# Three pieces of GpSimd's work around windowed attention move between engines

### What is the reference?

```python
block, window = (32, 16)
nb = S // block                                              # 768 // 32 = 24
k_sum = k.reshape(B, H, nb, block, D).max(axis=3)
v_sum = v.reshape(B, H, nb, block, D).mean(axis=3)           # the block means
...
a = np.exp(scores_all)
a = a / (np.sum(a, axis=-1, keepdims=True) + 1e-09)
v_all = np.concatenate([v, v_sum], axis=2)
attn = np.matmul(a, v_all)
...
h = x @ w_in                                                 # x is attn with heads side by side: 1536 x 512; w_in 512 x 1024
```

### Which lines change?

ScalarE writes the later part of the spread means of pairs 2 and 3 (both heads, sub-blocks 4 to 11) and the whole of the second head's for pairs 6 and 7. GpSimd makes only the high part of the last chunk of `W_in`, and VectorE subtracts it to get the low part, ahead of its three chunks of `W_out`. Of the widest level of the sums of v for blocks 64 to 127 of the first set, VectorE adds one half and GpSimd the other.

```diff
+        BY_ACT = [(n, FIRST, h) for n in (2, 3) for h in range(2)] + [(n, 0, 1) for n in (6, 7)]
...
             def block_means(c, half=0):
                 if c == 0:
+                    pool.wait_ge(vblocks_loaded[0], 32)
+                    x, w = vblocks[P // 2:P, 0, :], BLOCK * D // 4
+                    pool.tensor_tensor(x[:, w:2 * w], x[:, w:2 * w], x[:, 3 * w:4 * w], ALU.add).then_inc(vsum_step, 1)
+                    vsteps[0] += 1
+                    pool.wait_ge(vsum_step, vsteps[0])
                     pool.wait_ge(wide_levels_added, 1)
...
+                if i == KD - 1:
+                    pool.tensor_copy(win_hi[:, i, :], win_raw[:, i, :]).then_inc(win_hi_done, 1)
+                    return
                 split(win_raw[:, i, :], win_hi[:, i, :], win_lo[:, i, :], win_hi_done, win_split, i)
...
                 for h in range(2):
+                    if (n, j0, h) in BY_ACT:
+                        continue
...
-            finish_win(3)
+            split_win(3)
             split_wout(0)
...
             pool.wait_ge(q_in_psum, PAIRS)
+            pool.wait_ge(win_split, KD)
...
+            def spread_means(n, j0, h):          # ScalarE
+                s, c, i = n % VS, n // (HPM // 2), (2 * n + h) % HPM
+                act.wait_ge(vmean_ready, n + 1 if n < 4 else n // 2 + 3)
+                act.wait_ge(v_loaded[s], v_landed(n))
+                act.activation(vw[LOCAL:KEYS, s, h, j0:SUBS, 0:D],
+                               vmean[i * QUAD:i * QUAD + NB, c, None, :].broadcast_to([NB, SUBS - j0, D]),
+                               ACT.Copy).then_inc(means_spread_by_act, 1)
...
+                if t in (2, 3) and (n, FIRST, t - 2) in BY_ACT:
+                    spread_means(n, FIRST, t - 2)
+                if t == 2 and (n, 0, 1) in BY_ACT:
+                    spread_means(n, 0, 1)
...
             def add_wide_level(c, rows, loaded):
                 dve.wait_ge(vblocks_loaded[c], loaded)
-                x, width = vblocks[rows, c, :], BLOCK * D // 2
-                dve.tensor_tensor(x[:, 0:width], x[:, 0:width], x[:, width:2 * width], ALU.add).then_inc(wide_levels_added, 1)
+                x, w = vblocks[rows, c, :], BLOCK * D // 4
+                dve.tensor_tensor(x[:, 0:w], x[:, 0:w], x[:, 2 * w:3 * w], ALU.add).then_inc(wide_levels_added, 1)
+
+            def win_low(i):
+                dve.wait_ge(win_hi_done, i + 1)
+                dve.tensor_tensor(win_lo[:, i, :], win_raw[:, i, :], win_hi[:, i, :].bitcast(F32),
+                                  ALU.subtract).then_inc(win_split, 1)
...
                 if u == UNITS:
+                    win_low(KD - 1)
                     for i in range(1, KF // 2):
                         wout_low(i)
```

More of the change, by code:

```diff
@@ L255, in fused_layers_kernel @@
         v_loaded = [sem("v_loaded0"), sem("v_loaded1"), sem("v_loaded2")]
-        halo_filled, means_spread = sem("halo_filled"), sem("means_spread")
+        halo_filled, means_spread, means_spread_by_act = sem("halo_filled"), sem("means_spread"), sem("means_spread_by_act")
         win_loaded = [sem(f"win_loaded{i}") for i in range(KD)]
@@ L368, in fused_layers_kernel, with spread_by_pool @@
         WIN_BEHIND = {4: (0,), 6: (1,), 7: (2, 3)}
+        BY_ACT = [(n, FIRST, h) for n in (2, 3) for h in range(2)] + [(n, 0, 1) for n in (6, 7)]
+        def spread_by_pool(n, j0):
+            parts = [(i, j) for i in range(n + 1) for j in ((0, FIRST) if i < PARTED else (0,)) if (i, j) <= (n, j0)]
+            return sum((i, j, h) not in BY_ACT for i, j in parts for h in range(2))
         def runs_of(x, step, count, length):
@@ L1587, in attend @@
                     pe.wait_ge(halo_filled, n + 2 if n else 1)
-                    pe.wait_ge(means_spread, 2 * n + 2 * PARTED + 2 if n >= PARTED else 4 * n + 2)
+                    pe.wait_ge(means_spread, spread_by_pool(n, 0))
+                    if (n, 0, 1) in BY_ACT:
+                        pe.wait_ge(means_spread_by_act, BY_ACT.index((n, 0, 1)) + 1)
                 if n == 0 and 2 * t == FIRST:
@@ L1591, in attend @@
                 if n < PARTED and 2 * t == FIRST:
-                    pe.wait_ge(means_spread, 4 * n + 4)
+                    if (n, FIRST, 1) in BY_ACT:
+                        pe.wait_ge(means_spread_by_act, BY_ACT.index((n, FIRST, 1)) + 1)
+                    else:
+                        pe.wait_ge(means_spread, spread_by_pool(n, FIRST))
                 if u % TG == 0 and w >= 1:
```

### What did one profiled run look like?

One profiled execution on the slowest core, in us unless ns is written; L12 is line 12 of the kernel. 1 busy time (PEld: TensorE's weight loads), 2 busy tenths in 40 slices (PEclk: granted clock), 3 DMA queues, 4 the chain that ended last, 5 costly groups with the idle time before them and its releaser, 6 DMA issues.

```text
span 485.6 us, 8440 instructions
## 1 busy us (share of the span) xinstructions
PE 474.5 (98%) x3120; PEld 411.2 (85%) x3120; DVE 334.7 (69%) x712; ACT 283.8 (58%) x512; POOL 227.6 (47%) x225
## 2 busy tenths in 40 slices
PE   8999999899999999999999999999999999999997
PEld 7666666687998799999998998988988989988985
DVE  3688777868885777555696778777765776676460
ACT  3788787448865775267673565456546555345432
POOL 3799979994826605960062694144212432240000
PEclk9999999999999999999999999999999999999999
DMA  9999997000000022000221212212125212210003
GB/s 206 196 205 195 235 200 248 1 1 0 2 0 1 1 87 89 2 0 1 82 93 56 74 45 86 86 45 63 68 87 180 81 45 86 88 43 18 26 1 130
DMA packets 52092, 38.29 MB, mean 79 GB/s; under 512 B 34140, under 2 KB 44380, under 8 KB 51548
## 3 DMA queue, kind: packets, MB, share of 16 engines
q1 hardware_dynamic: 52052, 37.76, 29.7%
HBM read 34.60 MB, written 3.15 MB: 78 GB/s over the span
## 4 chain that ended last, share of the span: by engine, by line
PE 84%; POOL 5%; DVE 3%; DMA 2%; SPq 2%; ACT 2%; issue 1%; POOLq 0%; ACTq 0%; DVEq 0%
PE bank L1740 9%; PE bank L1739 9%; PE bank L1738 9%; PE bank L1722 8%; PE bank L1723 8%; PE bank L1721 8%; PE bank L1693 4%; PE bank L1695 4%; PE bank L1694 4%; PE bank L1511 2%; PE bank L1513 2%; PE bank L1512 2%; PE bank L1772 2%; PE bank L1679 2%; PE bank L1774 2%; PE bank L1773 2%
## 5 line engine op out<-in xcount | busy, mean ns | idle before, releaser
L685 POOL TENSOR_TENSOR wraw<-wraw 128x256 f32<-128x256 f32 x64 | 76.2, 1191 | 140.7 <-DMA wraw<-in_w_in 136.7
L1740 PE MATMUL bank<-vhi,g_lo 128*128 128x512 f32 x192 | 76.1, 396 | 0.0
L1723 PE MATMUL bank<-yhi,wlo 128*128 128x384 f32 x224 | 74.9, 334 | 0.0
L1738 PE MATMUL bank<-vhi,g_hi 128*128 128x512 f32 x192 | 74.6, 389 | 0.0
L1739 PE MATMUL bank<-vlo,g_hi 128*128 128x512 f32 x180 | 71.0, 394 | 0.0
L1722 PE MATMUL bank<-ylo,whi 128*128 128x384 f32 x210 | 70.6, 336 | 0.0
L1721 PE MATMUL bank<-yhi,whi 128*128 128x384 f32 x210 | 70.1, 334 | 0.0
L1342 DVE TENSOR_TENSOR wlo<-wraw,whi 128x896 fp32r<-128x896 f32 x30 | 40.3, 1378 | 11.3 <-ACT whi L938 11.2
L1693 PE MATMUL bank<-lnt_hi,wout_hi 128*128 128x384 f32 x128 | 45.7, 357 | 0.4 <-DVE lnt_lo L1286 0.3
L1695 PE MATMUL bank<-lnt_lo,wout_hi 128*128 128x384 f32 x128 | 43.1, 337 | 0.0
L1694 PE MATMUL bank<-lnt_hi,wout_lo 128*128 128x384 f32 x128 | 42.9, 335 | 0.0
(11 more groups left out here) (206 smaller groups left out, 1122.1 us busy)
## 6 DMA issues: line engine op xcount, KB each, us to landing
wraw<-in_w_in SPq DMA_DIRECT2D x32, 256.0 KB, 3.0
vraw<-in_w_out SPq DMA_DIRECT2D x15, 512.0 KB, 3.5
vblocks<-in_v SPq DMA_DIRECT2D x15, 256.0 KB, 5.3
kraw<-in_k SPq DMA_DIRECT2D x16, 192.0 KB, 6.6
qraw<-in_q SPq DMA_DIRECT2D x16, 192.0 KB, 4.8
out<-osb SPq DMA_DIRECT2D x12, 256.0 KB, 2.1
vw<-in_v SPq DMA_DIRECT2D x7, 384.0 KB, 6.9
win_raw<-in_w_in SPq DMA_DIRECT2D x4, 512.0 KB, 4.9
```

What stands on the lines that cost most here:

```text
L685: pool.tensor_tensor(w[:, :, dst, :], w[:, :, x, :], w[:, :, y, :], ALU.subtract).then_inc(w2in_sums, 1)
L1723: last = pe.matmul(dst, wlo[s][:, i, wb, :], yhi[b][:, yb, i, :], start=False, stop=(i == KH - 1), skip_group_check=True)
L1738: pe.matmul(dst, g_hi[:, n % GSLOTS, cols], vhi[s][:, odd, :], start=first, stop=False)
L1740: last = pe.matmul(dst, g_lo[:, n % GSLOTS, cols], vhi[s][:, odd, :], start=False, stop=final)
```

### How fast was the old version?

| | |
|---|---|
| time, median of 3 runs | 486.3 us (485.91 to 486.35) |
| the profiled execution's own time | 487.43 us |
| its span | 485.6 us |
| TensorE busy (matmul) | 474.5 us, 98% |
| VectorE busy | 334.7 us, 69% |
| ScalarE busy | 283.8 us, 58% |
| GpSimd busy | 227.6 us, 47% |
| granted TensorE clock | 1.00 throughout |

### What happened to the run time?

About level: a run takes 0.19% more time than it did.

The changed kernel took 487.06 us (median of 22 runs, 486.19 to 487.94) against 486.16 us of the kernel before (22 runs, 485.06 to 486.86): a ratio of 1.0019, with a 95% interval of 1.0013 to 1.0025. It is 0.9 us slower. Forecast was 484.4 us.

A forecast was written before the change was run, and what follows sets the result against it. TensorE, busy 98% of the span, bounds the kernel. A product beginning 1.4 to 2.8 us earlier, shorter waits for means and perhaps 0.3 us of new waits sum to about 2 us gained: 484.4 us, range 483.2 to 486.0.

The forecast's parts named there:

- TensorE waits 1.6 us for the spread means and 1.4 us for the low part.: Attention stage up to the first row products: GpSimd makes TensorE wait 1.6 us (means) and 1.4 us (W_in's low part).
- Five small copies more on ScalarE cost perhaps 0.3 us.: Attention stage: the spread copies moved to ScalarE, counted as five, bring perhaps 0.3 us of new waits.
- The low part is ready at 86.8 to 88.2.: Before the first row products: VectorE finishes W_in's last low part then, so TensorE's instruction begins 1.4 to 2.8 us earlier.
- The allowance of 1.3 to 2.8 us: End of the attention stage: time allowed for VectorE's low part after GpSimd's last high part, due near 85.4.
- The rival that was named: Attention stage: ScalarE stands still for means or a late load before its exponentials; 488.3 us; slower by over 0.2%: 0.07.
- The rival's other half: VectorE's extra subtraction pushes its W_out parts into the normalisation that TensorE needs; within the rival's 2 us lost, 488.3 us.
- The shift should last to the end.: Behind the first row products TensorE hardly waits, so its 1.4 to 2.8 us earlier start should last.

### Why was the prediction wrong?

**The main cause.** Two of the three moves cost about half a microsecond each, and the waits for GpSimd that they take away are mostly not there. Set against a second trace of the kernel before, instruction by instruction, TensorE in the change falls back by 0.52 us in the stretch in which the six copies stand on ScalarE (from 30 us on), and by 0.39 us at the end of that stretch, at the first product that takes the last chunk of `W_in`, whose low part VectorE now makes. That is 0.91 us, and 0.9 us were measured. The same two places in the traces of the kernels that were run (us by which TensorE falls back against the second trace of before):

| kernel | stretch of the copies | last chunk of `W_in` |
|---|---|---|
| the change | 0.52 | 0.39 |
| the change, low part made before GpSimd goes on to W_out | 0.44 | 0.40 |
| ScalarE's copies alone, put into the kernel before | 0.77 | 0.00 |
| the change without ScalarE's copies, low part made before W_out | -0.03 | 0.41 |
| the change without ScalarE's copies | -0.07 | 2.46 |
| the kernel before with 2.4 us less of sums on GpSimd | -0.05 | 0.00 |

The times bear out the cost of the copies: with the low part made before W_out, the kernel took 486.0 us without them (ratio to before 0.9997, 0.9981 to 1.0013) and 487.06 us with them (1.0015, 1.0004 to 1.0025). When each copy was made twice and nothing else was changed, the time rose by 6.0 us, to 493.04 us, and in its trace TensorE lost 3.94 us at the six places for 4.2 us more of ScalarE. The copies alone, put into the kernel before without the rest of the change, took 486.30 us (1.0008, 0.9997 to 1.0018): the same direction, but not clear by itself. The 0.4 us of the low part rest on the traces: the kernel that has it and no copies was level with before, in an interval that leaves room for 0.4 us.

**"TensorE waits 1.6 us for the spread means and 1.4 us for the low part."** This was the step that failed first. It holds for the one profiled execution that it was read from. There a transfer of v landed late and GpSimd's last sums began at 65.26 us; in a second trace of the same kernel they began at 63.80, TensorE waited 0.4 us for the means, and its product did not wait for the low part. With 2.4 us taken off GpSimd's sums in that stretch, and nothing added, the kernel stayed at 485.83 us against 485.95 (ratio 1.0003, 0.9991 to 1.0015). GpSimd was busy without a gap there, but it was not what TensorE waited for. A sign was in the numbers given: the profiled execution took 487.43 us, 1.1 us more than the median of the timed ones.

**"Five small copies more on ScalarE cost perhaps 0.3 us."** They are six, and the term was too small. The prediction gives no working for it. ScalarE was busy 75 to 85% of each 10 us, but that share is an average; the copies stand in the units in which ScalarE also makes `xt_hi` and the copies of the turned probabilities, and these hold VectorE and TensorE within the same unit. Against the second trace of before, the trace of the change shows TensorE falling back by 0.24, 0.18, 0.29 and 0.31 us at pairs 2 and 3 and by 0.36, 0.12 and 0.47 us at pairs 6 and 7: 1.97 us, for 4.2 us of copies. Steps back of 0.60, 0.14 and 0.54 us around 48 and 56 us, where waits fall away, make up 1.28 us of it, and smaller steps 0.17 us: 0.52 us are left. Of the steps back only the 0.54 us is a wait for means; the profile names no releaser for the other wait. So a part of the gain that the prediction put on shorter waits for means does exist, and is smaller than what it is paid with.

**"The low part is ready at 86.8 to 88.2."** It was ready at 89.51, and this step failed too. The allowance of 1.3 to 2.8 us for VectorE's subtraction was near for the instruction (1.22 us in the change), but it was counted from the end of GpSimd's high part, forecast at 85.4 and in fact at 84.69 us. VectorE comes to it in its own order, behind the last `xt_lo` of the attention, at 88.29. In the second trace of the kernel before, GpSimd had the low part ready at 88.14 and TensorE took it at 88.24 without a wait; in the change VectorE has it ready at 89.51 and TensorE takes it at 89.56, of which 0.93 us is how late TensorE was already and 0.39 us is new. So the move cost 0.4 us where it was to give back 1.4 to 2.8 us. Where TensorE and VectorE come earlier, the low part meets GpSimd's W_out: with ScalarE's copies left out, it took 3.26 us, TensorE waited 2.29 us, its clock fell to 0.50 for a while, and the kernel took 489.33 us. Letting GpSimd wait for the low part brought this back to 486.0 us. So the second part of the change has a further cost of its own that the first part hides: the change is not the sum of its parts, and taking out ScalarE's copies alone makes it worse.

**The rival that was named**, ScalarE standing still ahead of its exponentials, priced at 488.3 us, went in the right direction; slower by over 0.2% had a chance of 0.07. It was to happen through waits of ScalarE for means or loads. It happened without any such wait, by the length of the copies alone. The rival's other half, VectorE's parts of W_out pushed into the normalisation, cost nothing that the traces show: behind the first row products TensorE falls back no further.

**"The shift should last to the end."** This held: behind the first row products (from 100 us) the lateness against the second trace of before stays the same to the last TensorE instruction, within 0.05 us in every trace.

**The halved level of the sums of v** gained nothing. VectorE's row and GpSimd's, from the timeline of the change:

```profile
18.62 1.27 POOL L587 TENSOR_TENSOR vblocks<-vblocks 64x512 f32<-64x512 f32 x1
...
19.14 1.30 DVE L1221 TENSOR_TENSOR vblocks<-vblocks 64x512 f32<-64x512 f32 x1
```

Half the level took VectorE 1.30 us beside GpSimd, the whole of it 1.22 us alone before. TensorE's wait behind it went from 0.48 to 0.56 us. That is all that the traces show of this part; in times the 0.08 us cannot be seen.

### What carries over to other kernels?

Before a wait of one profiled execution is priced, look whether that execution's own time is typical of the timed ones, and if waits end with a transfer's landing, take a second trace: here 3.0 us of waits were 0.4 us in the next one. Work moved to an engine is to be placed in its order within one unit of the loop: when the engine comes to it, what stands right behind it, and who waits for that; the engine's busy share says little. Here VectorE came to the low part 3.6 us after its input was ready. And when two engines' elementwise work moves to the same stretch, look at what the relieved engine does next, because it may hold up the one that took over.

### What did the runs show that was not expected?

A subtraction of two SBUF operands on VectorE, 128 x 1024, took 1.22 us with GpSimd standing still and 3.26 us when it started 0.20 us after a like subtraction on GpSimd; it ended 1.08 us after GpSimd's (86.52 + 2.38 = 88.90, and 86.72 + 3.26 = 89.98). That is one behind the other, not both at a lower rate, and GpSimd's 2.38 us were no longer than its usual 2.37. The Trainium skill, SBUF — State Buffer, section "Who interferes with whom", says that a VectorE instruction with two SBUF inputs contends with a GpSimd instruction that reads SBUF, that the shared ports are an exclusive lock, and that the order of issue decides which of the two blocks. The traces agree, at both places where it can be seen: at 18.62 us GpSimd began 0.52 us ahead, and VectorE ended 0.55 us after it (19.89 and 20.44).

A wait of 2.29 us, after which TensorE worked again, was followed by a granted clock of 0.50 between 91 and 94 us and cost 1.5 us on top; the wait of 1.39 us in the first trace of before was followed by no fall. The length of the wait alone does not decide this. With the copies doubled, these are TensorE's waits at pairs 6 and 7, and the stretch from 79 to 82 us, in which the 0.50 is the granted clock:

```profile
78.04 0.45 PE L1647 MATMUL bank<-vw,pt 120*64 120x65 f32 x8 [1.14 <-POOL vw L638]
89.21 0.45 PE L1647 MATMUL bank<-vw,pt 120*64 120x65 f32 x8 [1.17 <-ACT vw L872]
```

```profile
79.00:82.00 3.00, 3.00 (x24) 2.34 (x24) 1.74 (x6) 1.99 (x6) 2.92 (x2) 0.50 0.73 269
```

After 1.14 us the granted clock fell to 0.50 and TensorE lost 1.37 us more; after 1.17 us it stayed at 1.00. (For the first wait the profile names GpSimd's copy of pair 7's halo, which the product of pair 6 does not wait for; ScalarE's copy ended at 77.78, 0.26 us before the product, as at pair 7.) A wait that grows may thus cost more than itself, and these runs do not show when.

The first 24 transposes took 1.53 to 1.68 us in five traces, 2.07 and 2.08 us in two, 2.46 us in one, and 2.66 us in the trace of the change, with nothing different in TensorE's program up to there:

```profile
5.23 2.66 PE L1564 MATMUL bank<-ident,kraw 128*64 128x128 f32 x24
```

In the trace of the change most pairs of them start 0.21 us after the last pair, in the first trace of before 0.11 us from the third pair on. That the transposes begin at one of TensorE's two rates and end at the other is likely from this pace, but it is not shown: the profile gives the granted clock as 1.00 there. It puts single executions up to 1.1 us apart by 8 us of the span, more than the 0.9 us that were to be explained, so one trace against one trace does not settle such a difference by its span.
